# Weight preparation of a fused attention and two-layer kernel, taken two quads ahead and spread over two pairs

### Which function is being tuned?

```python
# q, k, v: (1, 6016, 256); w_in: (256, 2048); w_out: (2048, 256); all float32
qn = q / (np.linalg.norm(q, axis=1, keepdims=True) + 1e-06)
kn = k / (np.linalg.norm(k, axis=1, keepdims=True) + 1e-06)
s = kn.transpose(0, 2, 1) @ qn / tau
a = softmax(s)                       # (256, 256), over the last axis
x = (v @ a)[0]                       # (6016, 256)
h = x @ w_in1;  x = (h - np.tanh(h)) @ w_out1
h = x @ w_in2;  out = np.where(h > 0, h, np.exp(np.minimum(h, 0)) - 1) @ w_out2
```

### What was edited?

Six of the eight products `wf_product` stand ahead of quad 0 instead of four, in another order (both halves of a group of columns together), and the last two stand after P2 and P3 of quad 0. In the first pair the weight operands are made two quads ahead: the sums of quads 2 to 5 in quad 0 and those of 6 and 7 in quad 1. For the second block the sums, roundings and splits follow tables (`SUM2`, `PART2`, `PART_OUT2`) counted from quad 40, which reach to quads 50, 52 and 54 and stand at the end of a quad on VectorE. Each load of second-block weights has its own semaphore. The operands of pair 6 (the first of the second block) are made from the second quad of pair 5 on instead of the fourth, and P6 is made ahead of P3.

```diff
--- before.py
+++ after.py
@@ -33,7 +33,7 @@
 A11, A12, A22, S4, S1, S2, S3 = range(7)
 OPS = 7
 
-READY = {P1: 1, P2: 2, P5: 3, P3: 4, P6: 5, P4: 6, P7: 7}
+READY = {P1: 1, P2: 2, P5: 3, P6: 4, P3: 5, P4: 6, P7: 7}
 
 CHUNKS = [2, 2, 3] + [4] * 9 + [2, 2]
 ROW0 = [sum(CHUNKS[:i]) for i in range(len(CHUNKS))]
@@ -48,8 +48,16 @@
 BLOCK = 32
 COLUMN = 32
 
-WF_ORDER = [(0, 0), (1, 0), (0, 1), (1, 1), (2, 0), (2, 1), (3, 0), (3, 1)]
-WF_EARLY = 4
+WF_ORDER = [(0, 0), (0, 1), (1, 0), (1, 1), (2, 0), (2, 1), (3, 0), (3, 1)]
+WF_EARLY = 6
+
+
+
+SUM2 = {2: (0,), 4: (1,), 6: (2, 3), 8: (4, 5), 10: (6, 7)}
+PART2 = {3: (0,), 5: (1,), 7: (2, 3), 9: (4, 5), 11: (6,), 12: (7,)}
+PART_OUT2 = {5: (0,), 7: (1,), 8: (2,), 9: (3,), 10: (4,), 11: (5,), 13: (6,), 14: (7,)}
+
+SUM1 = {0: (2, 3, 4, 5), 1: (6, 7)}
 
 
 def summed_through(i, x):
@@ -58,6 +66,15 @@
 
 SUMMED_FOLD = [summed_through(LAST - 1, 1) + x + 1 for x in range(2)]
 SUMMED_ALL = summed_through(LAST, 1) + 2
+
+
+ROUND_BEFORE = {0: (P1,), 1: (P5,), 2: (P3,), 3: (P4,), 4: (P7,)}
+ROUND_AFTER = {0: (P2,), 1: (P6,)}
+
+
+def t_from(p):
+
+    return 1 if p == PAIRS else 3
 
 
 def place(n):
@@ -135,8 +152,8 @@
         loaded_k = [sem(f"loaded_k{i}") for i in range(RING)]
         loaded_q = [sem(f"loaded_q{i}") for i in range(RING)]
         loaded_tau, loaded_v, loaded_w_in1, loaded_w_out1 = sem("loaded_tau"), sem("loaded_v"), sem("loaded_w_in1"), sem("loaded_w_out1")
-        loaded_w_in2 = [sem(f"loaded_w_in2_{i}") for i in range(2)]
-        loaded_w_out2 = [sem(f"loaded_w_out2_{i}") for i in range(2)]
+        loaded_w_in2 = [sem(f"loaded_w_in2_{i}") for i in range(QUADS)]
+        loaded_w_out2 = [sem(f"loaded_w_out2_{i}") for i in range(QUADS)]
         loaded_x2 = sem("loaded_x2")
         tau_inverted = sem("tau_inverted")
         zeroed, ident_ready, ones_ready = sem("zeroed"), sem("ident_ready"), sem("ones_ready")
@@ -225,14 +242,14 @@
 
                 sp.wait_ge(h_ready["21"], FIRST2 - QUADS + u + 1)
                 cols = slice(2 * u * P, 2 * (u + 1) * P)
-                sp.dma_start(w_raw[:, :, u, 0, :], w_in2[0:P, cols].rearrange("p (s f) -> p s f", s=2)).then_inc(loaded_w_in2[u % 2], 16)
-                sp.dma_start(w_raw[:, LO, u, 1:3, :], w_in2[P:C, cols].rearrange("p (s f) -> p s f", s=2)).then_inc(loaded_w_in2[u % 2], 16)
+                sp.dma_start(w_raw[:, :, u, 0, :], w_in2[0:P, cols].rearrange("p (s f) -> p s f", s=2)).then_inc(loaded_w_in2[u], 16)
+                sp.dma_start(w_raw[:, LO, u, 1:3, :], w_in2[P:C, cols].rearrange("p (s f) -> p s f", s=2)).then_inc(loaded_w_in2[u], 16)
 
             def load_w_out2(u):
                 sp.wait_ge(g_used["12"], FIRST2 - QUADS + u + 1)
                 sp.wait_ge(g_used["21"], FIRST2 - QUADS + u + 1)
                 sp.dma_start(w_out_raw[:, 2 * u:2 * u + 2, :],
-                             w_out2[2 * u * P:2 * (u + 1) * P, :].rearrange("(s p) c -> p s c", p=P)).then_inc(loaded_w_out2[u % 2], 16)
+                             w_out2[2 * u * P:2 * (u + 1) * P, :].rearrange("(s p) c -> p s c", p=P)).then_inc(loaded_w_out2[u], 16)
 
             def store_out(p):
                 n = WIDTH[p]
@@ -329,8 +346,6 @@
                     pe.wait_ge(rq_on_diagonal, CC)
                 if n == 3:
                     pe.wait_ge(rq_ready, 1)
-                if n in (4, 5):
-                    pe.wait_ge(aT_ready, CC)
                 if n >= 6:
                     pe.wait_ge(wf_copied, n - 5)
                 for d in range(CC):
@@ -376,9 +391,8 @@
             def between(n, i):
 
                 if n == 0:
-                    if i < 2:
-                        wf_product(WF_EARLY + 2 * i)
-                        wf_product(WF_EARLY + 2 * i + 1)
+                    if i in (1, 2):
+                        wf_product(WF_EARLY + i - 1)
                     return
                 order = ("11", "22", "21", "12") if n % QUADS == 0 else ("11", "22", "12", "21")
                 second(n - 1, order[i])
@@ -440,7 +454,7 @@
                 if i < QUADS:
                     act.wait_ge(loaded_w_out1, 16)
                 else:
-                    act.wait_ge(loaded_w_out2[i % 2], 16 * ((i - QUADS) // 2 + 1))
+                    act.wait_ge(loaded_w_out2[i - QUADS], 16)
                 units = slice(2 * (i % QUADS), 2 * (i % QUADS) + 2)
                 nc.scalar.activation(w_out_hi[:, units, :], w_out_raw[:, units, :], ACT.Copy).then_inc(w_out_rounded, 1)
 
@@ -481,14 +495,16 @@
             round_t(0, P5)
             copy_aT(1)
             copy_wf(0)
-            round_t(0, P3)
             round_t(0, P6)
             copy_wf(1)
+            round_t(0, P3)
             copy_wf(2)
+            round_w(0)
+            copy_wf(3)
             round_t(0, P4)
             round_t(0, P7)
-            round_w(0)
-            copy_wf(3)
+            copy_wf(4)
+            round_w(1)
 
             def copy_bank(to, ps, n, done):
                 width = place(n)[2]
@@ -541,42 +557,32 @@
                 if moves and u == 1:
                     move_x2(p - 1, 1, 1)
                 if n == 0:
-                    copy_wf(4)
                     copy_wf(5)
-                if prepares:
-                    if u == 3:
-                        round_t(p + 1, P1)
-                    if u == 4:
-                        round_t(p + 1, P5)
-                    if u == 5:
-                        round_t(p + 1, P6)
-                    if u == 6:
-                        round_t(p + 1, P4)
-                    if u == 7:
-                        round_t(p + 1, P7)
-                if 0 <= n - (FIRST2 - QUADS + 2) < QUADS:
-                    round_w(n - (FIRST2 - QUADS + 2) + QUADS)
+                for op in ROUND_BEFORE.get(u - t_from(p + 1), ()) if prepares else ():
+                    round_t(p + 1, op)
+                for i in PART2.get(n - (FIRST2 - QUADS), ()):
+                    round_w(QUADS + i)
+                for i in PART_OUT2.get(n - (FIRST2 - QUADS), ()):
+                    round_w_out(QUADS + i)
                 act.wait_ge(p6_done, n + 1)
                 wait(act, g_ready["21"], n)
                 copy_bank(Z, X, n, z_seeded)
                 low(n, "11", Y)
                 if n == 0:
+                    round_w(2)
                     copy_wf(6)
-                    copy_wf(7)
                 round_g(n, "11")
-                if prepares:
-                    if u == 3:
-                        round_t(p + 1, P2)
-                    if u == 4:
-                        round_t(p + 1, P3)
-                if n + 1 < QUADS:
-                    round_w(n + 1)
-                if n < QUADS:
+                for op in ROUND_AFTER.get(u - t_from(p + 1), ()) if prepares else ():
+                    round_t(p + 1, op)
+                if 1 <= n and n + 2 < QUADS:
+                    round_w(n + 2)
+                if 1 <= n < QUADS:
                     round_w_out(n)
-                if 0 <= n - (FIRST2 - QUADS + 2) < QUADS:
-                    round_w_out(n - (FIRST2 - QUADS + 2) + QUADS)
                 low(n, "22", h22)
                 low(n, "12", h12)
+                if n == 0:
+                    copy_wf(7)
+                    round_w_out(0)
                 if moves and u == 0:
                     move_x2(p - 1, 0, 0)
                     move_x2(p - 1, 1, 0)
@@ -639,9 +645,9 @@
             def sum_w(i):
 
                 if i < QUADS:
-                    dve.wait_ge(wf_copied, (3, 4, 6, 8)[i // 2])
+                    dve.wait_ge(wf_copied, 2 * (i // 2 + 1))
                 else:
-                    dve.wait_ge(loaded_w_in2[i % 2], 16 * 2 * ((i - QUADS) // 2 + 1))
+                    dve.wait_ge(loaded_w_in2[i - QUADS], 16 * 2)
                 raw, a21 = w_raw[:, LO, i % QUADS], w_raw[:, HI, i % QUADS, 0, :]
                 nc.vector.tensor_tensor(raw[:, S1, :], a21, raw[:, A22, :], ALU.add).then_inc(w_summed, 1)
                 nc.vector.tensor_tensor(raw[:, S3, :], raw[:, A11, :], a21, ALU.subtract).then_inc(w_summed, 1)
@@ -703,14 +709,15 @@
             split_t(0, P2)
             split_t(0, P5)
             form_t(0, P6)
+            split_t(0, P6)
+            sum_w(0)
             split_t(0, P3)
-            split_t(0, P6)
             form_t(0, P4)
             form_t(0, P7)
+            split_w(0)
+            sum_w(1)
             split_t(0, P4)
-            sum_w(0)
             split_t(0, P7)
-            split_w(0)
 
             def form_g(n, b, src):
                 p, u, width, part = place(n)
@@ -758,14 +765,11 @@
                     turn_out(p - PAIRS - 1, 1, 1)
                 if n > 0:
                     split_g(n - 1, "21")
-                if n + 1 < QUADS:
-                    sum_w(n + 1)
-                if 0 <= n - (FIRST2 - QUADS + 1) < QUADS:
-                    sum_w(n - (FIRST2 - QUADS + 1) + QUADS)
-                if 0 <= n - (FIRST2 - QUADS + 2) < QUADS:
-                    split_w(n - (FIRST2 - QUADS + 2) + QUADS)
```

(32 more changed lines are left out.)

### What does the profiler show before the change?

The page is one execution under the profiler, slowest core; times in us unless marked ns, Lnnn a source line. Parts: engine busy times, 40 slices in busy tenths (PEclk is TensorE's granted clock), DMA queues, the critical chain, the costliest instruction groups (busy, mean ns, idle before and its releaser), DMA issues.

```text
span 1080.9 us, 13685 instructions
## 1 busy us (share of the span) xinstructions
PE 1041.3 (96%) x4556; PEld 854.6 (79%) x4556; DVE 824.8 (76%) x1378; ACT 758.5 (70%) x1340; POOL 0.8 (0%) x7
## 2 busy tenths in 40 slices
PE   8979999999999999999999999999999999999996
PEld 7847778888888888888787887887887887888895
DVE  5758987777776876775898887787787787787765
ACT  6556776766766766766668776877777786777773
POOL 0000000000000000000000000000000000000000
PEclk9999999999999999999999999999999999999999
DMA  9912002102102001012113003003002101100201
GB/s 358 301 31 39 1 1 58 21 1 62 17 1 59 15 1 40 1 39 69 48 51 103 1 1 79 0 1 73 7 1 60 20 1 47 28 1 0 39 2 34
DMA packets 117558, 46.24 MB, mean 43 GB/s; under 512 B 100336, under 2 KB 108528, under 8 KB 117232
## 3 DMA queue, kind: packets, MB, share of 16 engines
q1 hardware_dynamic: 117056, 44.45, 15.4%
q10 hardware_dynamic: 432, 0.92, 0.3%
HBM read 33.03 MB, written 12.32 MB: 42 GB/s over the span
## 4 chain that ended last, share of the span: by engine, by line
PE 85%; DVE 8%; issue 3%; ACT 2%; DMA 1%; SPq 0%; ACTq 0%; DVEq 0%
PE r_ps L282 14%; PE r_ps L284 14%; PE r_ps L283 14%; PE x_ps L282 6%; PE x_ps L284 5%; PE x_ps L283 5%; PE z_ps L282 3%; PE z_ps L284 3%; PE z_ps L283 3%; PE x_ps L289 2%; PE q_ps L289 2%; PE q_ps L282 2%; PE q_ps L283 2%; PE q_ps L284 2%; PE y_ps L284 2%
## 5 line engine op out<-in xcount | busy, mean ns | idle before, releaser
L515 ACT ACTIVATE g_hi<-g 128x512 fp32r<-128x512 f32 (+1 forms) x384 | 236.8, 617 | 172.1 <-DVE g L720 74.3
L591 DVE TENSOR_TENSOR g_lo<-g,g_hi 128x512 fp32r<-128x512 f32 (+1 forms) x384 | 259.4, 676 | 51.6 <-ACT g_hi L515 43.1
L282 PE MATMUL r_ps<-g_hi,w_out_hi 128*128 128x512 f32 (+1 forms) x768 | 297.1, 387 | 0.4 <-DVE g_lo L591 0.4
L283 PE MATMUL r_ps<-g_lo,w_out_hi 128*128 128x512 f32 (+1 forms) x768 | 296.6, 386 | 0.0
L284 PE MATMUL r_ps<-g_hi,w_out_lo 128*128 128x512 f32 (+1 forms) x768 | 296.5, 386 | 0.0
L282 PEld LDWEIGHTS r_ps<-g_hi,w_out_hi 128*128 128x128 f32 x768 | 144.7, 188 | 28.3 <-DVE g_lo L591 0.8
L284 PEld LDWEIGHTS r_ps<-g_hi,w_out_lo 128*128 128x128 f32 x768 | 144.6, 188 | 27.5
L283 PEld LDWEIGHTS r_ps<-g_lo,w_out_hi 128*128 128x128 f32 x768 | 144.8, 189 | 27.2
L282 PE MATMUL x_ps<-t_hi,w_ops 128*128 128x512 f32 (+1 forms) x288 | 117.8, 409 | 20.2 <-DVE w_ops L591 12.7
L284 PE MATMUL x_ps<-t_hi,w_ops 128*128 128x512 f32 (+1 forms) x288 | 111.5, 387 | 0.0
L283 PE MATMUL x_ps<-t_lo,w_ops 128*128 128x512 f32 (+1 forms) x288 | 111.4, 387 | 0.0
(11 more groups left out here) (106 smaller groups left out, 1496.8 us busy)
## 6 DMA issues: line engine op xcount, KB each, us to landing
v_blocks<-v_dram SPq DMA_DIRECT2D x40, 128.0 KB, 3.0
x_scratch<-side SPq DMA_DIRECT2D x20, 256.0 KB, 2.1
vt<-x_scratch SPq DMA_DIRECT2D x20, 256.0 KB, 3.6
out_dram<-side SPq DMA_DIRECT2D x80, 64.0 KB, 1.9
k_ring<-k_dram SPq DMA_DIRECT2D x9, 512.0 KB, 8.5
q_ring<-q_dram SPq DMA_DIRECT2D x9, 512.0 KB, 9.3
w_in_sb<-moe_w_in_dram SPq DMA_DIRECT2D x1, 2048.0 KB, 9.5
w_out_raw<-moe_w_out_dram SPq DMA_DIRECT2D x1, 2048.0 KB, 15.2
```

Source lines behind the costliest of these rows:

```text
L282: nc.tensor.matmul(ps, w_hi, m_hi, start=start, stop=False, skip_group_check=True)
L283: nc.tensor.matmul(ps, w_hi, m_lo, start=False, stop=False, skip_group_check=True)
L515: nc.scalar.activation(g_hi[b][n % DEPTH[b]][:, 0:width], g[b][:, 0:width], ACT.Copy).then_inc(g_rounded[b], 1)
L591: return nc.vector.tensor_tensor(lo, x, hi.bitcast(F32), ALU.subtract)
```

### What were the times without the change?

| | |
|---|---|
| time, median of 3 runs | 1082.47 us (1082.26 to 1084.25) |
| the profiled execution | 1082.65 us, span of its trace 1080.9 us |
| TensorE (PE) busy | 1041.3 us, 96% |
| VectorE (DVE) busy | 824.8 us, 76% |
| ScalarE (ACT) busy | 758.5 us, 70% |
| mean granted TensorE clock | 0.993 of full speed |

### What was predicted before the run?

TensorE, busy 96% of the span, was taken to set the end, so only its idle time could be won. About 9 us from the first pair and 4 from the second block gave 13 us less, 1069.5 us, expected within 1064.5 to 1076.

### What happened to the run time?

New time over old: 0.986, so faster.

| | before | changed |
|---|---|---|
| time, median of 4 runs each | 1082.74 us | 1067.84 us (1067.26 to 1068.39) |
| ratio, 95% interval | | 0.986 [0.9843, 0.9877] |
| profiled execution | | 1068.39 us, span of its trace 1066.6 us |
| mean granted TensorE clock | 0.993 | 0.998 |

A forecast was written before the change was run, and what follows sets the result against it.

The forecast's parts named there:

- The distance of two quads: First pair: with operands two quads ahead, TensorE's waits of 0.88 to 1.51 us before quads 2 to 6 go, about 5 us.
- The longer wait for the attention matrix: Before quad 0: product 1 needs the matrix's second half, copied at 52.94, and waits about 1.9 us more; net win about 1.5 us.
- The pause before quad 1: First pair: TensorE's 3.24 us wait before quad 1 falls to the tanh chain, an estimated 1.5 us left, 1.7 us won.
- The clock: First pair: fewer pauses give back about 1 us of the granted clock, which was 0.86 after the pause before quad 1.
- The second block: From 500 to 600 us: 4.5 us of TensorE's idle plus 1 us of clock, less about 1.5 us crowding: about 4 us.
- The crowding: Quads 48 to 51: VectorE gets two sets of sums or splits at once, costing about 1.5 us.
- The forecast's strongest way to no gain at all: New TensorE waits in quad 0 and quads 48 to 51, plus the longer matrix wait, eat the whole gain; 1085 us.

### Why the total was right and its second half wrong

The forecast was 1069.5 us and 13 us less; measured were 1067.84 us and 14.9 us less. The total was near, but by luck, for two misses cancelled: 9 us were forecast for the first pair and 14.6 measured, 4 us for the second block and nothing measured.

**Main cause.** The gain comes from the first pair, where TensorE no longer waits for the low halves of the weight operands. With the first pair changed and the second block's schedule left as before, the kernel took 1067.57 us, all of the gain. In the trace of before, TensorE waits for low halves before each of quads 0 to 7, 12.7 us in all; in the trace after, never. With the operands put back to one quad ahead the waits returned (7.2 us in 7 waits) and the kernel took 1074.44 us: the second quad of distance is worth about 6.1 us by the spacing of the quads, nearly all of it in quads 2 to 7, which took 67.80 us before, 62.12 after and 67.64 with one quad of distance.

Quads 0 and 1 took 30.02 us before and 20.88 after, and 21.44 with one quad of distance, so their gain has another source. With only four of the eight weight products ahead of the first quad the kernel took 1071.14 us, 3.0 us lost by the spacing. The other 5.5 us or so stayed in both of these variants and were not isolated by a run. The traces show what goes with them: the wait before quad 0 is 1.30 us instead of 3.44 even with four products ahead, the one before quad 1 is 1.52 us there instead of 3.24, and the clock stays up. The low half of the first operand begins earlier, because operands of v now stand behind it. VectorE before and after:

```profile
60.26 1.09 DVE L591 TENSOR_TENSOR w_ops<-w_raw,w_ops 128x896 fp32r<-128x896 f32 x1 [0.41 <-ACT w_ops L435]
```

```profile
58.71 1.08 DVE L597 TENSOR_TENSOR w_ops<-w_raw,w_ops 128x896 fp32r<-128x896 f32 x1
```

**The distance of two quads: right, a little small.** About 5 us were forecast for the waits before quads 2 to 6; quad 7 waits 0.88 us too and was left out. Quads 2 to 7 fell by 5.7 us. Quad 2 fell by 1.07 us (11.36 to 10.29) where the wait that went was 0.89 us, so the wait had cost about 0.2 us on top of its length.

**The longer wait for the attention matrix: the step that failed in the first pair.** It was forecast that the second product would wait about 1.9 us more for the other half of the attention matrix, the length of the product that no longer covers it. It waited 0.47 us. The transposes behind the first product start no later than before (52.37 us against 52.53), and only transpose and copy, up to 53.17 us, lie between; the length of a product was taken for the wait, where the wait ends with the copy. This alone is 1.4 us of the missing 5.6.

**The pause before quad 1: right in cause, too careful.** It was forecast that 1.5 of the 3.24 us would be left, behind the tanh chain; 0.18 us were left. The last product stands behind P3 and covers the chain. With four products inside the quad, the last two of them ahead of P7, TensorE waited 1.52 us there.

**The clock: right in kind, too small.** About 1 us was forecast. Before, the granted clock was 0.90 from 61.5 to 78.7 us and 0.86 from 78.7 to 91, after pauses of 3.44 and 3.24 us; stretches at the lower level of 1.2 GHz show it as matmuls that begin 0.42 us apart instead of 0.23:

```profile
62.38 0.63 PE L282 MATMUL q_ps<-t_hi,w_ops 128*128 128x512 f32 x1
62.81 0.63 PE L283 MATMUL q_ps<-t_lo,w_ops 128*128 128x512 f32 x1
```

After, the clock is 1.00 in both stretches. The first six matmuls of quad 0 and the eight of two weight products took 6.12 us before (61.50 to 67.62); in the kernel with four products ahead, which has the same order there and a clock of 1.00, they took 4.50 us (60.03 to 64.53). From the first matmul of quad 1 to that of quad 2 it is 12.97 us before, and from quad 2 to quad 3 11.35 us, with a wait of 0.88 or 0.89 us at the end of each. That is 1.6 us twice, some 3.2 us in all. The Trainium skill ("TensorE: Matmul & The Clock Gate", What's actually happening) says that the throttled state is the default and activity releases it; the trace agrees, with the low level right behind the two pauses.

The four steps missed by 0.7 us (distance), 1.4 us (copy), 1.3 us (pause before quad 1) and 2.2 us (clock), together about the 5.6 us by which the first pair was forecast too small. The account is not closed to the last part: in quad 1 a new wait of 0.67 us stands before the first product with the output weights. The profile names no releaser for it; it ends at 73.12 us, right after VectorE's low half of these weights (72.34 to 73.03 us).

**The second block: the step that was wrong.** The forecast was 4.5 us of idle time plus 1 us of clock, less 1.5 us of crowding in quads 48 to 51. The first half happened and was larger: quads 41 to 46 fell by 10.3 us. Before, TensorE waited 6.4 us there behind additions and activation steps on VectorE, which itself had stood 5.32 us behind the load of the first weights, and the clock was 0.83 from 500 to 510 us; after, these quads have no wait of TensorE and a clock of 1.00. The crowding was 10.8 us, in quads 47 to 54, seven times its forecast. Its 1.5 us were given no working beyond a busy VectorE (9.27 of 10 us at 540 us) and the steps that it gets twice. What counts is a loop: the end of one quad's activation on VectorE releases ScalarE's copies, these release the next activation, and so round, 8.6 us a quad without weight steps against 10.35 us of TensorE work. Each weight step that stands in line in this loop is added to it, on either engine; beyond 1.75 us a quad (an estimate, 10.35 less 8.6) it costs its full length. Quad 50 had 3.1 us of them and took 11.72 us, with VectorE busy 9.5 of 11.7 us and ScalarE 7.8: neither was full. The windows of the changed kernel for quads 49 to 51 (length; busy us of PE, PEld, DVE, ACT, POOL; PEclk; DMA share; GB/s):

```profile
559.30:573.40 14.10, 11.05 (x47) 8.19 (x46) 9.35 (x19) 10.38 (x19) 0.00 (x0) 1.00 0.18 66
573.40:585.10 11.70, 10.78 (x47) 8.27 (x46) 9.49 (x19) 7.84 (x15) 0.00 (x0) 1.00 0.00 1
585.10:598.30 13.20, 10.84 (x47) 8.33 (x46) 10.74 (x21) 9.62 (x18) 0.00 (x0) 1.00 0.00 1
```

Three runs settle this. With the same steps spread so that no quad had two sets, but left at the end of a quad, the kernel took 1066.15 us: 1.7 us less than the changed kernel, so a fixed amount in line costs about the same however it is spread. With the same spread steps put on VectorE at the start of a quad, into a gap in which VectorE waits for ScalarE, it took 1059.57 us. With the changed kernel's doubled steps at the start of a quad, 4.5 us of them in one gap in quad 48, it took 1063.41 us: 4.4 us less than at the end, but 3.8 us more than the spread ones. The Trainium skill ("Perfetto Trace Analysis", Optimizing Scalar/DVE Operations) names this case, the two engines not saturated and yet the cause of bubbles on another, and says that breaking up instructions may let work finish sooner. No run here broke an instruction up; spreading whole steps over more quads gave 1.7 us, and the place 6.6 us.

Not all is accounted for. The early operands of the next pair of tiles came with the second block's schedule and were not tried alone, and quads 51 to 54 stayed 0.2 to 1.2 us longer than TensorE's work in the variant of 1059.57 us.

**The forecast's strongest way to no gain at all** named four spots: the four sets of sums in quad 0, the late last two products, the longer wait for the attention matrix, and the crowded quads 48 to 51. The sums and the late products left hardly a wait: the sums ended at about 66.8 us and the wait before quad 1 was 0.18 us. The wait for the matrix was 0.47 us. The crowding did happen, and ate what the second block had won.

### What carries over to other kernels?

Where two engines hand a chain to each other and neither is full, do not size an added step by their busy shares: follow the chain once round, take it from the time of the bounding engine's work, and count only that slack as free. Then put side work where its engine waits for the other one, and not at the end of a round, where the other waits for it, and put no more into one such gap than it holds. Compare the start of each round in both traces before you explain a total: here a lead of 24.9 us and a loss of 10.8 us had met in a number that looked like the forecast.

### What was not expected of the hardware?

A pause costs more than its length twice over: 3.24 us of wait before quad 1 were followed by a quad that took 1.6 us more than the next at a granted clock of 0.86, and a wait of 0.89 us, which left the clock at 1.00, still cost 1.07 us.
